# A dense block whose transposes move from TensorE to the DMA crossbar

**Profiler page.** One profiled execution on the slowest core, in us unless ns is written; L12 is line 12 of the kernel. 1 busy time (PEld: TensorE's weight loads), 2 busy tenths in 40 slices (PEclk: granted clock), 3 DMA queues, 4 the chain that ended last, 5 costly groups with the idle time before them and its releaser, 6 DMA issues.

```text
span 671.2 us, 10403 instructions
## 1 busy us (share of the span) xinstructions
PE 571.8 (85%) x2960; PEld 302.9 (45%) x2961; DVE 423.4 (63%) x783; ACT 246.0 (37%) x242; POOL 225.4 (34%) x111
## 2 busy tenths in 40 slices
PE   6889984589958977979879779779986889999997
PEld 5789872234423433434334334334443444454543
DVE  4876677225497657656666666757532878777761
ACT  0424551002063413413223232251712667576652
POOL 2483722456495405314223232254406610000000
PEclk9979996779998989979899899898998999999999
DMA  8957962589966764773682693594435610000001
GB/s 320 401 177 249 364 245 78 112 215 222 219 197 203 186 180 125 178 197 69 172 258 63 155 270 75 141 250 111 109 71 154 181 52 30 16 31 16 31 20 45
DMA packets 112099, 103.83 MB, mean 155 GB/s; under 512 B 92945, under 2 KB 93073, under 8 KB 107473
## 3 DMA queue, kind: packets, MB, share of 16 engines
q1 hardware_dynamic: 100176, 47.68, 28.8%
q10 hardware_dynamic: 7344, 40.98, 17.6%
q0 software_dynamic: 4560, 14.95, 8.0%
HBM read 65.83 MB, written 15.47 MB: 121 GB/s over the span
## 4 chain that ended last, share of the span: by engine, by line
PE 60%; DVE 17%; issue 12%; DMA 5%; ACT 2%; POOL 1%; SPq 1%; ACTq 1%; DVEq 1%; POOLq 0%
PE bank L1032 27%; PE bank L1024 25%; DVE work L796 4%; DMA work<-work 3%; PE bank L988 2%; PE bank L985 2%; DVE work L637 2%; DMA rows<-qkv 2%; PE bank L1063 1%; PE bank L947 1%; DVE work L789 1%; DVE work L622 1%; DVE hun L657 1%; DVE work L797 1%; DVE work L771 1%
## 5 line engine op out<-in xcount | busy, mean ns | idle before, releaser
L544 POOL TENSOR_TENSOR raw<-raw,whi 128x2048 f32<-128x2048 f32 x36 | 150.0, 4174 | 208.6 <-ACT whi L338 204.9
L1032 PE MATMUL bank<-whi,work 128*128 (+1 forms) x640 | 157.3, 394 | 21.0 <-issue 15.4
L1024 PE MATMUL bank<-whi,work 128*128 (+1 forms) x640 | 148.9, 387 | 12.8 <-issue 8.3
L338 ACT ACTIVATE whi<-raw 128x2048 f16<-128x2048 f32 x36 | 68.0, 1906 | 211.7 <-PE bank L1024 137.2
L1032 PEld LDWEIGHTS bank<-whi,work 128*128 128x128 f16 x640 | 64.2, 101 | 102.6 <-issue 37.5
L771 DVE TENSOR_SCALAR work<-work 128x512 f16<-128x512 f16 (+1 forms) x57 | 43.3, 760 | 99.2 <-DMA work<-work 99.2
L1024 PEld LDWEIGHTS bank<-whi,work 128*128 128x128 f16 x640 | 63.5, 99 | 91.9 <-issue 19.7
L1024 PE MATMUL bank<-wlo,work 128*128 (+1 forms) x320 | 83.9, 410 | 22.9 <-DVE work L771 22.9
L344 ACT ACTIVATE wlo<-raw 128x2048 f16<-128x2048 f32 x36 | 68.5, 1903 | 52.6 <-POOL raw L544 52.6
L1032 PE MATMUL bank<-wlo,work 128*128 (+1 forms) x320 | 77.7, 387 | 1.7 <-DVE work L771 1.7
L1024 PEld LDWEIGHTS bank<-wlo,work 128*128 128x128 f16 x320 | 33.1, 104 | 66.8 <-issue 34.3
(11 more groups left out here) (132 smaller groups left out, 570.7 us busy)
## 6 DMA issues: line engine op xcount, KB each, us to landing
raw<-weights ACTq DMA_DIRECT2D x36, 1024.0 KB, 5.4
rows<-qkv SPq DMA_DIRECT2D x24, 512.0 KB, 6.7
expert_out<-work SPq DMA_DIRECT2D x28, 256.0 KB
x_by_tile<-work ACTq DMA_DIRECT2D x12, 256.0 KB, 5.3
out<-work SPq DMA_DIRECT2D x12, 256.0 KB, 2.0
expert_out<-rows SPq DMA_DIRECT2D x1, 1792.0 KB, 15.8
work<-work SPq DMA_TRANSPOSE x85
rows<-x_by_tile,slot_tok POOLq DMA_INDIRECT x33
```

The costliest lines, as they stand in the source:

```text
L338: nc.scalar.activation(whi[:, at:at + WC], raw[:, j, :], ACT.Copy).then_inc(hi_done, 1)
L544: nc.gpsimd.tensor_tensor(raw[:, j, :], raw[:, j, :], whi[:, at:at + WC], ALU.subtract).then_inc(raw_reduced, 1)
L1024: last = M(bank_q[:, a * 512:(a + 1) * 512], part[:, k, :], w[:, bass.ds(at + (k * F + a * 512), 512)], start=start and k == 0, stop=stop ...
L1032: last = M(obank, part[:, k, :], w[:, bass.ds(at + (WHALF + k * DM), DM)], start=start and k == 0, stop=stop and k == KF - 1)
```

**Old kernel.**

| | us |
|---|---|
| median of 3 runs | 680.32 (678.92 to 681.5) |
| span of the profiled execution | 671.2 |
| TensorE busy | 571.8 (85%) |
| VectorE busy | 423.4 (63%) |
| ScalarE busy | 246.0 (37%) |
| GpSimd busy | 225.4 (34%) |

**Task.**

```python
def _moe_ref(x, ...):
    ...
    top2_w = np.exp(top2_l)
    top2_w /= top2_w.sum(-1, keepdims=True) + 1e-09
    ...
            out[mask] += top2_w[mask, k, None] * (h @ w2[e])

def _moe2_ref(x, w_in, w_out, g_ln):
    h = x @ w_in
    h_max = np.max(h, axis=-1, keepdims=True)
    e = np.exp(h - h_max)
    sm = e / (np.sum(e, axis=-1, keepdims=True) + 1e-09)
    solu = h * sm
    mu = np.mean(solu, axis=-1, keepdims=True)
    var = np.mean((solu - mu) ** 2, axis=-1, keepdims=True)
    ln = (solu - mu) / np.sqrt(var + 1e-06) * g_ln
    return (ln @ w_out).astype(np.float32)
```

**Patch.** x is split into fp16 halves by rows before it is turned: ScalarE writes the high half, VectorE the low half, and one DMA transpose (128x1024 fp16) turns both. There are two x buffers, in the weights' staging buffer, which is free by then. z is split the same way: ScalarE writes the high half, GpSimd the low half (two instructions of 512 columns, after its gathers in program order), and each is turned by a DMA transpose of its own. TensorE makes no transposes in this block, its second product takes the halves in the order high, third, low, and alternates between two PSUM banks. The common factor of a pair of expert rows is folded into `unscale`, so that ScalarE no longer scales the first row. VectorE makes the sum of T+2 right after the maximum of T. All the transposes and the stores of the output are issued by SyncE, in one program order.

```diff
 @block.sync
-            with sp.Fori(0, NC) as i:
+            def turn_x2(T, q, reused):
+                sp.wait_ge(x2_low, T + 1)
...
+                sp.dma_start(x2_turned_to[q], x2row[q], transpose=True).then_inc(x2_turned[q], 16)
+            def turn_z(T, q, reused):
+                for part, ready, turned in ((0, z_hi, z_hi_turned[q]), (1, z_low, z_lo_turned[q])):
+                    sp.wait_ge(ready, T + 1)
...
+                    sp.dma_start(zparts[q][part], zrow[q][:, part * F:(part + 1) * F], transpose=True).then_inc(turned, 16)
...
+            for q in range(2):
+                turn_x2(q, q, False)
+            for q in range(2):
+                turn_x2(q + 2, q, True)
+                turn_z(q, q, False)
+            with sp.Fori(1, NC - 1) as i:
+                for q in range(2):
+                    store_y(i - 1, q)
+                    turn_x2(i * 2 + (q + 2), q, True)
+                    turn_z(i * 2 + q, q, True)
...
 @block.scalar
-            def scale_first(T):
...
+            def act_step(i, q, x, nxt, z, y):
+                T = i * 2 + q
+                exp_of(T, q, y)
                 if x:
+                    third_of_x2(1 - q, i + (q + 1))
+                if nxt:
+                    hi_of_x2(T + 2, q, i + 1)
                 if z:
+                    third_of_z(1 - q, i + q)
+                if y:
+                    copy_y(T - 2, q, i - 1)
+                normalise(T, q, i if y else None)
...
 @block.gpsimd
+            for T in range(NT):
+                q = T % 2
+                pool.wait_ge(z_hi, T + 1)
+                if T >= 2:
+                    pool.wait_ge(z_lo_turned[q], 16 * (T // 2))
+                for n in range(0, F, 512):
+                    last = nc.gpsimd.tensor_tensor(zrow[q][:, F + n:F + n + 512], u_sb[:, q, n:n + 512],
+                                                   zrow[q][:, n:n + 512], ALU.subtract)
+                last.then_inc(z_low, 1)
...
 @block.vector
-                V.tensor_scalar(unscale[:, bass.ds(T, 1)], st(q, 4), TINY, 2.0 ** -7, ALU.max, ALU.mult)
+                V.tensor_scalar(unscale[:, bass.ds(T, 1)], st(q, 4), TINY, small[:, 13, bass.ds(T, 1)], ALU.max, ALU.mult)
...
+            def low_of_x2(T, q):
+                dve.wait_ge(x2_hi, T + 1)
+                V.scalar_tensor_tensor(x2row[q][:, DM:2 * DM], x2[:, q, :], st(q, 5), x2row[q][:, 0:DM],
+                                       ALU.mult, ALU.subtract).then_inc(x2_low, 1)
...
 @block.tensor
+            def down2(T, q, count, used):
+                pe.wait_ge(z_hi_turned[q], count * 16)
+                if used:
+                    pe.wait_ge(y2_copied, T - 1)
+                second_product(zparts[q][0], whi, 0, start=True, into=ybank2[q])
                 pe.wait_ge(z_third, T + 1)
...
+                second_product(zparts[q][2], wlo, 0, into=ybank2[q])
+                pe.wait_ge(z_lo_turned[q], count * 16)
+                second_product(zparts[q][1], whi, 0, stop=True, into=ybank2[q]).then_inc(y2_done, 1)
...
+            keep_warm(WARM3, bank[:, 2, :], c16)
+            up2(0, 0, 1, False)
+            up2(1, 1, 1, False)
+            for q in range(2):
+                up2(2 + q, q, 2, True)
+                down2(q, q, 1, False)
+            with pe.Fori(2, NC) as i:
+                for q in range(2):
+                    up2(i * 2 + q, q, i + 1, True)
+                    down2(i * 2 + (q - 2), q, i, True)
+            down2(NT - 2, 0, NC, True)
+            keep_warm(14, bank[:, 2, :], c16)
+            down2(NT - 1, 1, NC, True)
```

More of the change, by code:

```diff
@@ L194, in retention_moe_solu @@
                   for q in range(2)]
+        spare = raw.rearrange("p j n -> p (j n)").bitcast(F16)
+        x2row = [spare[:, q * 2 * DM:(q + 1) * 2 * DM] for q in range(2)]
+        zrow = [spare[:, 4 * DM + q * 2 * F:4 * DM + (q + 1) * 2 * F] for q in range(2)]
+        x2parts = [[spare[:, 8192 + (q * 3 + n) * DM:8192 + (q * 3 + n + 1) * DM].rearrange("p (k t) -> p k t", t=P)
+                    for n in range(3)] for q in range(2)]
+        x2_turned_to = [spare[:, 8192 + q * 3 * DM:8192 + (q * 3 + 2) * DM].rearrange("p (k t) -> p k t", t=P)
+                        for q in range(2)]
         y_sb = w32(6912, 2 * DM).rearrange("p (b d) -> p b d", b=2)
@@ L205, in retention_moe_solu @@
         hbank = [bank[:, 0:2, :].rearrange("p a n -> p (a n)"), bank[:, 6:8, :].rearrange("p a n -> p (a n)")]
-        hTbank = bank[:, 2:4, :].rearrange("p a n -> p (a n)")
-        xbank, obank = bank[:, 4, :], bank[:, 5, :]
+        obank = bank[:, 5, :]
+        ybank2 = [bank[:, 4 + q, :] for q in range(2)]
         cst_loaded, gate_loaded, inputs_loaded = sem("cst_loaded"), sem("gate_loaded"), sem("inputs_loaded")
@@ L231, in retention_moe_solu @@
         pair_landed, pairs_gathered = [sem(f"pair_landed{n}") for n in range(4)], sem("pairs_gathered")
-        first_scaled, x2_range, x2_ready, x2_T = sem("first_scaled"), sem("x2_range"), sem("x2_ready"), sem("x2_T")
-        x2_hi, x2_low, x2_third = sem("x2_hi"), sem("x2_low"), sem("x2_third")
+        x2_range, x2_hi, x2_low, x2_third = sem("x2_range"), sem("x2_hi"), sem("x2_low"), sem("x2_third")
+        x2_turned, z_hi_turned, z_lo_turned = ([sem(f"{n}_turned{q}") for q in range(2)] for n in ("x2", "z_hi", "z_lo"))
         s_done, bias_done, exp_done, u_done = sem("s_done"), sem("bias_done"), sem("exp_done"), sem("u_done")
         var_done, rough_done, z_coef, z_done = sem("var_done"), sem("rough_done"), sem("z_coef"), sem("z_done")
-        z_third = sem("z_third")
-        zT_done, z_hi, z_low, y2_done, y2_coef, y2_copied = (
-            sem("zT_done"), sem("z_hi"), sem("z_low"), sem("y2_done"), sem("y2_coef"), sem("y2_copied"))
+        z_hi, z_low, z_third = sem("z_hi"), sem("z_low"), sem("z_third")
+        y2_done, y2_coef, y2_copied = sem("y2_done"), sem("y2_coef"), sem("y2_copied")
         waits_over = sem("waits_over")
@@ L318, in _, with store_y @@
             store_o(used)
-            with sp.Fori(0, NC) as i:
-                for q in range(2):
-                    sp.wait_ge(y2_copied, i * 2 + (q + 1))
-                    sp.dma_start(out[bass.ds(i * P + q * S, P), :], y_sb[:, q, :]).then_inc(out_stored[q], 16)
+            def turn_x2(T, q, reused):
+                sp.wait_ge(x2_low, T + 1)
+                sp.sem_inc(waits_over, 1)
+                if reused:
+                    sp.wait_ge(s_done, T - 1)
+                    sp.sem_inc(waits_over, 1)
+                sp.dma_start(x2_turned_to[q], x2row[q], transpose=True).then_inc(x2_turned[q], 16)
+            def turn_z(T, q, reused):
+                for part, ready, turned in ((0, z_hi, z_hi_turned[q]), (1, z_low, z_lo_turned[q])):
+                    sp.wait_ge(ready, T + 1)
+                    sp.sem_inc(waits_over, 1)
+                    if part == 0 and reused:
+                        sp.wait_ge(y2_done, T - 1)
+                        sp.sem_inc(waits_over, 1)
+                    sp.dma_start(zparts[q][part], zrow[q][:, part * F:(part + 1) * F], transpose=True).then_inc(turned, 16)
+            def store_y(i, q):
+                sp.wait_ge(y2_copied, i * 2 + (q + 1))
+                sp.dma_start(out[bass.ds(i * P + q * S, P), :], y_sb[:, q, :]).then_inc(out_stored[q], 16)
+            for q in range(2):
[4 more added lines that the diff above has]
+            with sp.Fori(1, NC - 1) as i:
+                for q in range(2):
+                    store_y(i - 1, q)
+                    turn_x2(i * 2 + (q + 2), q, True)
+                    turn_z(i * 2 + q, q, True)
+            for q in range(2):
+                store_y(NC - 2, q)
+                turn_z(NT - 2 + q, q, True)
+            for q in range(2):
+                store_y(NC - 1, q)
             for q in range(2):
@@ L437, in _, with hi_of_x2, third_of_x2, exp_of @@
             split_set(E, 0, True, False)
-            def scale_first(T):
[L442 to L446, removed]
-                act.wait_ge(x2_range, T + 1)
[L448 to L459, removed]
+            def hi_of_x2(T, q, reused):
+                act.wait_ge(x2_range, T + 1)
+                if reused is not None:
+                    act.wait_ge(x2_turned[q], reused * 16)
+                nc.scalar.activation(x2row[q][:, 0:DM], x2[:, q, :], ACT.Copy, scale=stat[:, q, 5:6]).then_inc(x2_hi, 1)
+            def third_of_x2(q, count):
+                act.wait_ge(x2_turned[q], count * 16)
+                nc.scalar.activation(flat(x2parts[q][2]), flat(x2parts[q][0]), ACT.Copy, scale=1.0 / LO).then_inc(x2_third, 1)
+            def exp_of(T, q, used):
                 act.wait_ge(bias_done, T + 1)
+                if used:
+                    act.wait_ge(z_low, T - 1)
                 nc.scalar.activation(u_sb[:, q, :], hbank[q], ACT.Exp, bias=stat[:, q, 1:2], scale=unscale[:, bass.ds(T, 1)],
                                      accum_out=stat[:, q, 2:3]).then_inc(exp_done, 1)
-            def normalise(T, q):
```

(146 more changed lines are left out.)

**Outcome.** New time over old: 0.9722, so faster.

| | before | after |
|---|---|---|
| median, first comparison, 20 runs each | 680.66 us | 669.77 us |
| ratio, first comparison (95% interval) | | 0.9722 (0.9672 to 0.9773) |
| medians, second comparison (13 and 4 runs) | 676.47 us | 668.97 us |
| ratio, second comparison (95% interval) | | 0.984 (0.9748 to 0.9932) |
| profiled span | 671.2 us | 660.4 us |

The kernel became faster. The ratios rest on the fast runs alone, in the first comparison on four of the changed kernel's twenty, and so that ratio (18.9 us of 680.3) is larger than the difference of all the medians (10.9 us). In the second comparison the ratio means 10.8 us of 676.5, and the medians differ by 7.5 us. Where a run has both, its time exceeds its span by 1.8 to 3.0 us, so most of the 9 us between the median and the profiled span of before is that this execution was quicker than the median.

A forecast was written before the change was run, and what follows sets the result against it. TensorE was taken to bound the dense stage; eight tiles saving 11 us, a tail about 2 us shorter and 2 us given back sum to -11 us, so 669.5 us, range 663 to 676.

The forecast's parts named there:

- the tile of the dense loop: Dense stage, TensorE: without the two transposes, which hold 1.37 us, a tile can fall from 11.73 to 10.36 us.
- that the transposes are taken away and the tile comes down: Dense loop: TensorE bounds it, so removing its transposes leaves two products of 5.18 us; eight tiles save 11 us.
- The path of z stays hidden: Dense loop: z's path from maximum to turning, an estimated 15 to 16 us, fits within four products, about 20.7 us.
- The start gains nothing: Start of the dense stage: the fifth first product starts near 559.4 us, against 559.09 before.
- 2 us given back: Start of the dense stage: a 2 us margin, set by no row, for matmuls running slower after TensorE's waits.
- the low half of the first z behind GpSimd's 24 gathers: Start: gathers end near 540 us, last landing near 542; low half at 544, turned at 547.3.
- The tail: After the last first product: about 2 us shorter; two z transposes and an output-bank wait go, a DMA landing comes in.
- an eighth tile's 1.37: From the fifth first product on: eight tiles were counted as saving 1.37 us each, 11 us.

**Why the prediction was right in its mechanism and wrong in its sum.**

**Main cause: the tile of the dense loop.** It fell from 11.72 us (82.05 us for seven tiles) to 10.36 us (72.52), 9.5 us in all. TensorE is busy through the whole loop in both kernels, at the full clock, so the 12 transposes per tile were paid in full. When twelve transposes of a constant that nothing reads were put back into the changed kernel, the tile went to 11.67 us, the stage rose by 14.2 us, and the kernel was no longer faster than before (1.0058, 1.0019 to 1.0097). The prediction had 10.36 us a tile, 1.37 less than before; that is what was measured.

**What it had too simply: that the transposes are taken away and the tile comes down.** That would not have sufficed. In the kernel before, with ten of the twelve transposes left out, the tile came down only to 11.42 us, where two remaining transposes and the products need about 10.6 (an estimate: 10.36 and a sixth of 1.31). Behind TensorE stood three chains of nearly its length: the sum of the pair at the end of VectorE's step, the copy of the single output bank behind the norm on ScalarE, and the norm that TensorE's own transpose of z waited for ahead of the next second product. In that kernel with few transposes the tile was 11.31 us with the sum moved, 11.38 with the copy moved, and 11.10 with both. The change removes the transposes and moves all three: the sum stands behind the maximum, two output banks are copied ahead of the norm, and z is turned off TensorE, which waits for it four products after the tile's maximum instead of two. The sum alone, moved with all transposes kept, left the tile at 11.67 us. That the third chain alone holds 11.10 us is read from the chain of waits, not isolated; the moved sum stands in that chain itself.

**The path of z stays hidden: right.** In the changed kernel a tile's first product ends at 587.0 us, the turned high half lets ScalarE go on at 603.3, and the second product starts at 607.6: 16.3 us of path in 20.6 us of room, where the prediction had 15 to 16 in 20.7. A transpose landed 3.0 us after its issue at the median, against the 3.2 that was put in.

**The start gains nothing: wrong, it lost 5.0 us.** Put in were 0.3 us, and 2 us given back for matmuls that run slower after waits. The cause had been named, the low half of the first z behind GpSimd's 24 gathers, but two links were mis-sized. The prediction had the low half begin 36.9 us after the first gather of expert rows; it began at 39.5, for the gathers took 35.8 us from the first issue to the last instead of 33.5. GpSimd waited 4.8 us in them for earlier gathers to land, where it had waited 0.8 before; in all four traces with DMA transposes in this stage it waited 3.1 to 8.5 us, in the six without them 0 to 0.9. That the transposes slow the landings is the likely reason, not isolated. The turned low half was awaited until 547.17, 45.2 us after the first gather where 42.2 had been put in. The second link is the eight matmuls that it let go: they took 3.39 us instead of 1.89, at a granted clock of 0.54, the lower level of 1.2 GHz for most of them, after TensorE had stood idle for 2.56 us. With the low half of the first tile alone put on VectorE, the fifth tile's first product came 53.2 us after the first gather instead of 59.0 and 58.4, and the stage took 153.2 us instead of 158.5 and 157.9.

**The tail** was predicted 2 us shorter, beside an eighth tile's 1.37, and from the start of the last tile's first product to the end it is 3.1 us shorter. The two terms overlap: in the tail the kernel before turns z twice, 0.87 us each, and x not at all, so one of these transposes was counted twice. A wait of 0.87 us for the output bank went too, and the sum came out near.

**The sum and the range: too small a gain.** The step that failed is that the whole time would change by what the stage changes: the prediction put the stages ahead at nothing, without a reason. The trace of the stage gives 7.6 us less, not the predicted 11: 9.5 for the seven tiles of the loop and 3.1 for the tail, less the 5.0 lost at the start. The first comparison's ratio means 18.9 us, which puts the changed kernel at 661.4, below the range. Its medians differ by 10.9, and the changed kernel's 669.8 lies on the forecast of 669.5; that is luck, since the stage's own gain was 3.4 us smaller than forecast. Measured again, the same kernel came to a ratio of 0.984 (0.9748 to 0.9932), 10.8 us of 676.5, and to medians 7.5 us apart. The stage explains no more than some 8 us: in two traces it took 158.5 and 157.9 us, against 166.1 before. The stages ahead of it, whose large instructions the change leaves as they were, took 501.9 and 513.5 us in these same two traces of one kernel, and 499.8 to 513.9 in the ten traces of the two kernels and their variants. The range of 663 to 676 had been drawn for what the change does, with no room for how the rest of the program differs from run to run. What makes those stages differ, and whether the surplus of the first comparison is more than that, stays open.

**What to carry to other kernels.**

When an engine is busy through a whole loop, leave its work out in an experiment before counting on the gain: chains just short of the bound take over at once, here at 11.42 us under 11.72, and the gain comes in full only where these are moved too. A transfer engine that takes work over also takes over its order: TensorE's own transpose put its wait two products after the tile's maximum, the DMA transpose let it be four. Work put on an engine behind its earlier queue is paid for at the first tile (5 us here), so try giving the first tile to another engine; and where the stages ahead differ by 14 us from run to run, compare the stage.

**What the runs showed of the hardware.**

VectorE was held up while GpSimd subtracted. Timeline of the changed kernel, GpSimd's subtraction and VectorE's two instructions beside it:

```profile
588.25 2.27 POOL L627 TENSOR_TENSOR raw<-work,raw 128x512 f16<-128x512 f32 x2 [6.88 <-ACT raw L512]
...
588.42 1.00 DVE L890 TENSOR_TENSOR stat<-stat,unscale 128x1 f32<-128x1 f32 x1
...
589.41 1.66 DVE L861 SCALAR_TENSOR_TENSOR work<-rows,small 128x512 f32 x1
```

One element per partition took 1.00 us where it took 0.16 in the next tile, and the sum 1.66 instead of 0.75. The first ended about when the first of GpSimd's two instructions did (half of 2.27 us), the sum 0.55 us after the second. Two tiles later the same two took 1.12 and 1.65 us. It cost nothing here, since TensorE stayed busy throughout the loop. The Trainium skill, "SBUF — State Buffer", section "Who interferes with whom", says that a VectorE instruction with two inputs in SBUF contends with a GpSimd instruction that reads SBUF, and that the one that comes second is blocked; the trace agrees (1.00 against 0.16 us).

An fp32 transpose of 128x128 cost TensorE 0.11 us in a row of twelve (1.31 us); where only one was left, its record lasted 0.27 us. The Trainium skill, "TensorE: Matmul & The Clock Gate", section "Part 4: PE-mode transpose", gives about 275 ns for one in a kernel's context; the single record agrees, but in a row each costs well under half of that, so for a row the measurement decides.

A DMA transpose of 128x1024 fp16 landed 3.0 us after its issue at the median, and up to 5.7 us after it while the gathers ran. The gathers themselves landed 3.3 to 5.5 us after their issue.
